# The first routed expert of an attention and two-MoE kernel: nine token tiles loaded by slot, the last three placed by matrix products

## The diff under test

The slots of expert 0 are loaded as soon as the first nine tiles are scattered. The rows of the last three tiles are placed beside them: each tile's rows, split into high and low parts, are multiplied by a matrix that VectorE makes, with a 1 where a row's count equals the slot number and the row chose expert 0. These products and the transposes of the nine tiles' rows are summed in the same PSUM banks, one for each of the three feature blocks. The last three tiles are scattered behind that, the slots of expert 0 are loaded a second time for their gates and token numbers, and expert 1's slots are transposed in the last output tile of expert 0. The unused products are cut from 69 to 4. The order of work for group 2 and for the last tiles in the last domain block moves as well, the counts per expert are built up in two steps, and the first pair of routed experts is taken out of the loop. The diff, cut to its core:

```diff
+    FIRST_SLOT_STEPS = (1, 3, 5)
-    WARM_SHORT, WARM_COLS, WARM_GAP, WARM_LONG = 150, 24, 6, 50
+    WARM_SHORT, WARM_COLS, WARM_GAP, WARM_LAST = 150, 24, 6, 4
+        ps_slots = (bank[7], bank[3], bank[4])
...
+            sp.wait_ge(scattered, 16 * (TILES - NT))
+            load_slots(0, 0)
+
             sp.wait_ge(scattered, 16 * TILES)
+            sp.wait_ge(xs_psum, KT)
             load_slots(0, 0)
             load_slots(1, 1)
...
+            def place_rows(t):
+                n = t - (TILES - NT)
+                pe.wait_ge(slots_marked, n + 1)
+                pe.wait_ge(rows_lo_done, n + 1)
+                for k in range(KT):
+                    for low, rows in enumerate(tile_rows(t)):
+                        mm = pe.matmul(ps_slots[k][:, 0:CAP], rows[:, k * P:(k + 1) * P], tile_slots(t),
+                                       start=(n == 0 and low == 0), stop=(n == NT - 1 and low == 1), skip_group_check=True)
+                    if n == NT - 1:
+                        mm.then_inc(xs_psum, 1)
+
+            def place_loaded():
+                for n in range(NT):
+                    pe.wait_ge(x_slot_in[0][n], 16)
+                for k in range(KT):
+                    for n in range(NT):
+                        pe.matmul(ps_slots[k][:, n * P:(n + 1) * P], x_slot[0][:, n, k * P:(k + 1) * P], ident[:],
+                                  is_transpose=True, start=False, stop=False, skip_group_check=True)
...
-                    if c and n == 1 and f == 4:
+                    if c and (n, f) == ((0, 6) if c == LAST1 else (1, 4)):
                         count_earlier(c - 1)
-                    if c == LAST1 and n == 2:
-                        if f == 0:
-                            transpose_y(TILES - 3)
-                        if f == 2:
-                            transpose_y(TILES - 2)
-                        if f in (3, 4):
-                            logits(TILES - 6 + f)
+                    if c == LAST1:
+                        if (n, f) in ((1, 3), (2, 2)):
+                            transpose_y(TILES - 4 + n)
+                        if (n, f) in ((1, 7), (2, 5)):
+                            logits(TILES - 4 + n)
...
             count_earlier(LAST1)
             transpose_y(TILES - 1)
-            warm_routes(3)
+            place_rows(TILES - 3)
+            count_last(False)
             logits(TILES - 1)
-            count_last(False)
-            warm_routes(4)
+            place_rows(TILES - 2)
             count_last(True)
-            pe.matmul(ps_all, ones[:], one_hot[:].rearrange("p t e -> p (t e)"), start=True, stop=True).then_inc(all_ready, 1)
-            warm_routes(WARM_LONG)
+            place_loaded()
+            place_rows(TILES - 1)
+            warm_routes(WARM_LAST)
...
-            for n in range(NT):
-                transpose_slots(0, 0, n)
-                warm_routes(4)
...
+                def slots_there(f, k, low):
+                    if first and f == 0:
+                        pe.wait_ge(xs_done if low else xs_hi_done, k + 1)
...
                     for f in range(FT):
+                        if first and n == 0 and f in FIRST_SLOT_STEPS:
+                            transpose_slots(1, 1, FIRST_SLOT_STEPS.index(f))
...
+            def rows_to_hi(t):
+                act.wait_ge(dup_done, t + 1)
+                act.activation(tile_rows(t)[0], acc[:, t, 0:XD], ACT.Copy).then_inc(rows_hi_done, 1)
...
+            def rows_to_lo(t):
+                hi, lo = tile_rows(t)
+                dve.wait_ge(rows_hi_done, t - (TILES - NT) + 1)
+                dve.tensor_tensor(lo, acc[:, t, 0:XD], hi.bitcast(F32), ALU.subtract).then_inc(rows_lo_done, 1)
+
+            def mark_slots(t):
+                n = t - (TILES - NT)
+                dve.tensor_scalar(tile_slots(t), place[:], ps_count(t, t + 1)[:, 0, 0:1], hit[:, n:n + 1],
+                                  ALU.is_equal, ALU.mult).then_inc(slots_marked, 1)
...
                 for n in range(NT):
                     if c == LAST1 and n == 2:
+                        rows_to_lo(TILES - 3)
                         choose_expert(LAST1, 0)
                         choose_expert(LAST1, 1)
+                        route(dve.tensor_tensor(hit[:, 0:2], below[:, 0:2, 0], first[:, 0:2], ALU.is_equal))
+                        rows_to_lo(TILES - 2)
+                        gates_of(LAST1)
                     add_y(g, NT * c + n, n, prob[:, NT * c + n, e:e + 1])
...
-            for n in range(NT):
-                slots_to_lo(0, 0, n)
-            routed(0, 0, False)
+            for k in range(KT):
+                dve.wait_ge(xs_hi_done, k + 1)
+                dve.tensor_tensor(xs_lo[0][:, k, :], ps_slots[k][:, 0:CAP], xs_hi[0][:, k, :].bitcast(F32),
+                                  ALU.subtract).then_inc(xs_done, 1)
+            slots_of(LAST1)
+            routed(0, 0, False, first=True)
```

More of the change, by code:

```diff
@@ L99, in build_kernel @@
     PE_TILES = [NT * c + DOT_TILES for c in range(BLOCKS1 - 1)] + list(range(TILES - NT, TILES))
-    WARM_SHORT, WARM_COLS, WARM_GAP, WARM_LONG = 150, 24, 6, 50
+    WARM_SHORT, WARM_COLS, WARM_GAP, WARM_LAST = 150, 24, 6, 4
     TILE_ORDER = (2, 1, 0)
-    GROUPS = [range(NT * c, NT * (c + 1)) for c in range(LAST1)] + [range(TILES - NT, TILES - 1), [TILES - 1]]
+    GROUPS = [range(NT * c, NT * (c + 1)) for c in range(LAST1)] + [range(TILES - NT, TILES - 1), range(TILES - 1, TILES)]
+    PLACES = [slice(0, NT)] * LAST1 + [slice(0, NT - 1), slice(NT - 1, NT)]
     assert STAGE == KT * PF + PK * X and TAIL * 2 == P and BLOCKS1 == PIECES
@@ L233, in build_kernel @@
         ps_h, ps_y = bank[0:3], bank[3:6]
-        ps_all = bank[5][:, 0:TILES * E2]
+        ps_all = bank[5][:, 0:E2]
+        ps_slots = (bank[7], bank[3], bank[4])
         ps_yt = (bank[7], bank[0], bank[1])
@@ L242, in ps_count @@
         def ps_count(t, end):
-            where = bank[4][:, 0:E2] if t == TILES - 1 else bank[6][:, (TILES + t) * E2:(TILES + end) * E2]
-            return where.rearrange("p (t e) -> p t e", e=E2)
+            return bank[6][:, (TILES + t) * E2:(TILES + end) * E2].rearrange("p (t e) -> p t e", e=E2)
         def spread_bank(i, r, half):
@@ L251, in spread_bank, with slots_loaded, tile_rows, tile_slots @@
             return ps_first if isinstance(i, int) and (i, r, half) == (0, 2, 0) else ps_misc
+        def slots_loaded(e, par):
+            return 8 * e + (8 if par else 32)
         def xs_bank(e, par, n):
-            if isinstance(e, int) and e == 0:
-                return bank[7 - n]
             return bank[7 - (par + n) % 2]
+        def tile_rows(t):
+            n = t - (TILES - NT)
+            return xt_hi[:, n, 2 * BLOCK:3 * BLOCK], xt_lo[:, n, 2 * BLOCK:3 * BLOCK]
+        def tile_slots(t):
+            return xt_hi[:, t - (TILES - NT), 3 * BLOCK:4 * BLOCK]
         gates_in = sem("gates_in")
@@ L331, in build_kernel @@
         meta_done = sem("meta_done")
+        rows_hi_done = sem("rows_hi_done")
+        rows_lo_done = sem("rows_lo_done")
+        slots_marked = sem("slots_marked")
         xs_psum = sem("xs_psum")
@@ L569, in _, with up @@
                 attend(UNITS // 4 - 1, r, last_chunk=True)
-            def up(g, w, xh, xl, before_tile, rows=BLOCK):
+            def up(g, w, xh, xl, before_tile, rows=BLOCK, before_x=lambda f, k, low: None):
                 for f in range(FT):
@@ L662, in count_last @@
                 else:
-                    for s in range(t):
-                        pe.matmul(ps_count(t, TILES).rearrange("p t e -> p (t e)"), ones[:], one_hot[:, s, :],
-                                  start=(s == 0), stop=False, skip_group_check=True)
+                    pe.wait_ge(slots_marked, NT - 1)
+                    for where in (ps_count(t, TILES).rearrange("p t e -> p (t e)"), ps_all):
+                        for s in range(t):
+                            pe.matmul(where, ones[:], one_hot[:, s, :], start=(s == 0), stop=False, skip_group_check=True)
@@ L727, in transpose_slots, with routed @@
                 mm.then_inc(xs_psum, 1)
-            def routed(e, par, last, more):
+            def routed(e, par, last, more, first=False):
                 def ready(f):
-                    if not last and f in SLOT_STEPS:
+                    if not last and not first and f in SLOT_STEPS:
                         transpose_slots(e + 1, 1 - par, SLOT_STEPS.index(f))
-                    if f == 0:
+                    if f == 0 and not first:
                         pe.wait_ge(xs_done, 3 * e + 3)
@@ L786, in routed_pair, with next_pair @@
                 for par in range(2):
-                    routed(e + par, par, isinstance(e, int) and par == 1, more[par])
-            with pe.Fori(0, E2 // 2 - 1) as i:
-                routed_pair(2 * i)
+                    routed(e + par, par, isinstance(e, int) and e + par == E2 - 1, more[par], isinstance(e, int) and e + par == 0)
+            def next_pair():
                 for k in range(E2 - 2):
```

(126 more changed lines are left out.)

57 lines of the change are left out of this document (31 added, 26 removed).

## The program it belongs to

```python
x = attn_out.transpose(0, 2, 1, 3).reshape(1536, 320)
# domain experts
for e in range(4):
    h = np.maximum(x @ w1[e], 0.0)          # 320 -> 1024
    out += p[:, e:e + 1] * (h @ w2[e])      # 1024 -> 320
# routed experts; x is now the output above, capacity is 384
expert_idx = np.argmax(x @ w_gate, axis=1)
for i in range(N):
    e = expert_idx[i]
    if counts[e] < capacity:
        disp[e, counts[e]] = x[i]; pos[i] = counts[e]
        counts[e] += 1; keep[i] = True
h = np.maximum(np.einsum('ecd,edf->ecf', disp, w1), 0.0)
y = np.einsum('ecf,efd->ecd', h, w2)
for i in range(N):
    if keep[i]:
        out[i] = gate_w[i] * y[expert_idx[i], pos[i]]
```

## Where the time went without the edit

| what | before |
|---|---|
| median time of 3 runs | 599.28 us |
| lowest and highest of them | 596.26 and 1157.31 us |
| span of the profiled execution | 609.6 us |
| TensorE (PE) busy | 596.7 us, 98% of the span |
| VectorE (DVE) busy | 306.2 us, 50% |
| ScalarE (ACT) busy | 215.0 us, 35% |
| GpSimd (POOL) busy | 199.4 us, 33% |
| share of PE in the chain that ended last | 87% |

### Profiler output for the unedited kernel

One profiled execution on the slowest core, in us unless ns is written; L12 is line 12 of the kernel. 1 busy time (PEld: TensorE's weight loads), 2 busy tenths in 40 slices (PEclk: granted clock), 3 DMA queues, 4 the chain that ended last, 5 costly groups with the idle time before them and its releaser, 6 DMA issues.

```text
span 609.6 us, 10939 instructions
## 1 busy us (share of the span) xinstructions
PE 596.7 (98%) x4081; PEld 587.4 (96%) x4081; DVE 306.2 (50%) x700; ACT 215.0 (35%) x469; POOL 199.4 (33%) x221
## 2 busy tenths in 40 slices
PE   9999999999999999999999999999999998999996
PEld 9999998999999999999999999999989998899996
DVE  8455876223323322332332335876644498965472
ACT  6424575213312311321331231231305385646341
POOL 4243648111101101101110110242241567775461
PEclk9657999999999999999999999999989998999999
DMA  8743653981011011101101100111124657664400
GB/s 234 182 127 110 183 206 122 360 331 48 0 47 48 4 43 47 47 1 47 47 0 47 47 13 37 48 52 75 48 73 136 227 161 247 230 235 161 144 16 16
DMA packets 21699, 64.78 MB, mean 106 GB/s; under 512 B 3354, under 2 KB 11267, under 8 KB 21536
## 3 DMA queue, kind: packets, MB, share of 16 engines
q1 hardware_dynamic: 19744, 60.24, 30.9%
q0 software_dynamic: 1920, 4.07, 1.8%
HBM read 53.42 MB, written 13.01 MB: 109 GB/s over the span
## 4 chain that ended last, share of the span: by engine, by line
PE 87%; ACT 3%; DVE 3%; DMA 2%; issue 2%; POOL 1%; SPq 0%; POOLq 0%; DVEq 0%; ACTq 0%
PE bank L583 27%; PE bank L598 9%; PE bank L600 9%; PE bank L599 9%; PE bank L586 4%; PE bank L585 4%; PE bank L539 4%; PE bank L755 3%; PE bank L754 3%; PE bank L753 3%; PE bank L493 2%; PE bank L670 2%; PE bank L482 2%; PE bank L527 2%; PE bank L519 1%
## 5 line engine op out<-in xcount | busy, mean ns | idle before, releaser
L877 ACT ACTIVATE h_hi<-bank 128x384 fp32r<-128x384 f32 x192 | 94.7, 493 | 304.9 <-PE bank L586 304.9
L1336 DVE SCALAR_TENSOR_TENSOR h_lo<-bank,h_hi 128x384 fp32r<-128x384 f32 x192 | 105.8, 556 | 113.8 <-ACT h_hi L877 113.2
L990 POOL TENSOR_TENSOR w_lo_odd<-stage,w_hi_odd 128x512 fp32r<-128x512 f32 x24 | 31.3, 1303 | 147.0 <-DVE w_hi_odd L1286 119.6
L990 POOL TENSOR_TENSOR w_lo_even<-stage,w_hi_even 128x512 fp32r<-128x512 f32 x24 | 32.3, 1345 | 119.0 <-DVE w_hi_even L1286 105.4
L583 PE MATMUL bank<-xt_hi,w_hi_even 128*128 (+2 forms) x192 | 64.7, 337 | 3.2 <-DVE h_lo L1336 2.1
L583 PE MATMUL bank<-xt_hi,w_hi_odd 128*128 128x384 f32 (+2 forms) x192 | 63.2, 329 | 1.3 <-DVE h_lo L1336 1.3
L583 PE MATMUL bank<-xt_hi,w_lo_even 128*128 (+2 forms) x192 | 63.1, 329 | 0.0
L583 PE MATMUL bank<-xt_lo,w_hi_even 128*128 (+2 forms) x192 | 63.1, 329 | 0.0
L583 PE MATMUL bank<-xt_lo,w_hi_odd 128*128 128x384 f32 (+2 forms) x192 | 61.8, 322 | 0.0
L583 PE MATMUL bank<-xt_hi,w_lo_odd 128*128 128x384 f32 (+2 forms) x192 | 61.8, 322 | 0.0
L1345 DVE SCALAR_TENSOR_TENSOR acc<-bank,prob,acc 128x320 f32 (+1 forms) x36 | 19.9, 552 | 81.6 <-PE bank L600 81.6
(11 more groups left out here) (213 smaller groups left out, 1392.2 us busy)
## 6 DMA issues: line engine op xcount, KB each, us to landing
stage<-w_moe SPq DMA_DIRECT2D x48, 704.0 KB, 4.1
kvq<-kvq_tok SPq DMA_DIRECT2D x10, 516.0 KB, 4.6
slot_rows<-empty_row SPq DMA_DIRECT2D x1, 4632.0 KB, 23.2
x_slot<-slot_rows SPq DMA_DIRECT2D x24, 193.0 KB, 4.2
qk_pair<-qk_pair_t SPq DMA_DIRECT2D x24, 192.0 KB, 3.5
sig<-o_tok SPq DMA_DIRECT2D x4, 480.0 KB, 5.0
out<-empty_row SPq DMA_DIRECT2D x2, 960.0 KB, 19.7
wg_rows<-w_gate_rows SPq DMA_DIRECT2D x1, 1280.0 KB, 9.6
```

The source lines that it names most:

```text
L877: act.activation(h_hi[:, f, :], ps_h[f % 3][:, 0:BLOCK], ACT.Relu).then_inc(h_hi_done, 1)
L990: return pool.tensor_tensor(w1_lo[w][:, :, cols], raw1[:, 0:2, :], w1_hi[w][:, 0:2, cols].bitcast(F32), ALU.subtract)
L1336: dve.scalar_tensor_tensor(h_lo[:, f, :], ps_h[f % 3][:, 0:BLOCK], 0.0, h_hi[:, f, :].bitcast(F32), ALU.max, ALU.subtract).then_inc(h_done, 1)
```

## Measured

The edit hardly moved the run time (-0.47%).

| what | before | after |
|---|---|---|
| median time of 20 runs | 599.22 us | 593.53 us |
| lowest of them | 595.88 us | 591.95 us |
| span of the profiled execution | 609.6 us | 590.7 us |
| time of that execution | not given | 592.4 us |
| ratio of times | | 0.9953, 95% interval [0.9932, 0.9974] |

The ratio stands for 599.22 x 0.0047 = 2.8 us, between 1.6 and 4.1; the medians of all 20 runs differ by 5.7 us, the lowest times by 3.9. The ratio leaves out the slowest executions of either kernel, which have a lower mean granted clock, as the profiled one of before has (0.62 from 20 to 60 us, in the attention, which the change doesn't touch; its first domain block starts at 93.3 us, that of the kernel after at 78.7), so its span isn't compared, only stretches behind the attention.

The account below looks back on a forecast made before the run. TensorE was taken to bound this stretch except for 16.6 us at the turn to the routed experts. Arithmetic of 8.3 us, 0.6 for low parts and 1.4 for half clock moved the start from 462.8 to 456.7: 592.7 us, range 587.5 to 598.

Parts of the forecast that it names:

- The serial path: Between last domain and first routed product: tile 11's routing, scatter, reload and transposes take 16.6 us; scatter and reload leave it.
- arithmetic of 8.3 us: From 446.4 us, accumulation, transposes, placing products, counts, logits and a copy replace the old path, ending at 454.7 us.
- the nine earlier tiles: Last scatter at 445.72 us plus 6.1 us to the transpose: there at 452 even unmoved, so they don't set the path.
- VectorE's last accumulation: At the turn to the routed experts: pushed back by new VectorE work, 0.8 us, first term of the arithmetic.
- The 0.6 us for the three low parts: At the first routed expert's start: the three low parts pace the first tile by 0.6 us more.
- the half clock of before: TensorE's 1.2 GHz dip at 450 to 451 us now falls on useful products, costing about 1.4 us.
- the 6.1 us summed: At the turn: the start of the first routed expert is worth 456.7 us instead of 462.8.
- saving 6 to 7 us: Whole kernel: the earlier start of the routed experts saves this much of 599.28 us, just over 1%.
- an unlikely case: First two routed experts: losing 5 us in each gives about 603 us; slower by over 2% had chance 0.02.
- late reload of slots: Second routed expert: the late slot reload, with weights queued behind it, stalls it; 5 us lost in the unlikely case.
- half clock carried into expert 0: First routed expert: the sparse chain holds TensorE at half clock into it; 5 us lost in the unlikely case.

Follow-up runs that it names:

- the early slots: The changed kernel without the scatter of the last three tiles' rows and the wait for it; one execution, 597.92 us beside 607.06 for before.

## Looking back

### Why the time fell, and by less than forecast

The forecast was 592.7 us, 6 to 7 us less. The median is 593.53 us, but by the comparison the change is worth 2.8 us (1.6 to 4.1), by the traces 4.3. The mechanism of the gain was right and the direction too; the sum lacked a term, and that the median lies so near the forecast is in good part luck: it rests on medians that differ by 5.7 us where the fast executions differ by 2.8. The main cause of the shortfall is a pause of 2.50 us of TensorE in the second routed expert (expert 1), which hangs on where a jump lies in the code.

**The serial path: right, and the gain even undersized.** The forecast was that scatter, landing, reload and transposes of the last tile leave the path, that arithmetic of 8.3 us takes their place, and that the nine earlier tiles are there in time. The stretch from the last hidden block of the domain experts to the first of the routed ones fell from 31.94 to 24.44 us, by 7.50, and it is 24.43 to 24.45 us in all four other kernels that were built from the changed one. Nothing shows a cost of taking out 65 of the 69 unused products: the granted clock stayed at 1.00. With only the first pair of experts taken out of the loop, and the old path kept, that stretch was 33.3 us (some of it at half clock) and the time 1.0052 of before [0.9993, 1.0111]: the shorter path is what makes the kernel faster.

**The terms of that sum.** The arithmetic took 8.8 us instead of 8.3: VectorE's last accumulation, put at 0.8, held TensorE's next transposes back until 433.60 us, 1.6 us after the last domain product. The 0.6 us for the three low parts wasn't seen: from the first routed product to the first hidden block it took 1.64 us, and 1.70 before. And the forecast let the half clock of before (granted clock 0.50 from 450 to 451 us) fall on the placing products, at 1.4 us. In the kernel after the granted clock is 1.00 through the whole chain, in which TensorE is busy for 7.75 of 9.00 us, and the same in the four other kernels with this chain. This is the larger part of why the stretch came out better than the 6.1 us summed. Why the clock didn't fall here wasn't tested.

**The step that failed: "saving 6 to 7 us" took the rest of the kernel as unchanged.** What the change does to expert 0 and expert 1 was a term put at nothing. The only loss behind the turn was priced for an unlikely case, and as data coming late: the late reload of slots with weights queued behind it, half clock carried into expert 0. Neither happened: no wait of TensorE names the slots, and the granted clock is 1.00 from 442 to 452 us. What came is a pause of 2.50 us in expert 1 that is put down to issue, 13 products behind a jump over the code of the three-tile case; a load of code runs in it. Three kernels that execute the same TensorE products show that it hangs on the jumps and on the layout of the code: without the jumps in the first pair the pause is gone (expert 1 12.51 us instead of 14.99); with 64 products put into a branch that is never taken it is gone too (12.60), and the median is 591.0 us; with 16 it is 4.08 us, at the first product behind the jump, and the median is 596.39. The reading that fits all of this is that TensorE doesn't have the code yet, and that where the jump happens to lie sets how much of the wait shows. It isn't late data: with the slots of expert 1 loaded 8.7 us earlier the pause was 2.7 us.

In all three kernels with a pause, the product behind it starts 4.2 to 4.4 us after the jump (464.03 to 468.28 in the change, 472.4 to 476.67 with 16 products, 468.47 to 472.89 with the early slots), and 2.4 to 2.6 us after an instruction packet; in the change 13 products covered the first 1.75 us of this. The Trainium skill, "Runtime: NRT & Kernel Launch", section "Instruction fetch mechanics", says that code is refilled in blocks of 16 KiB, ahead in sequence only, and that a taken branch out of the window held stalls. The trace agrees with the blocks (27 instruction packets of queue q8, 0.44 MB, so 16 KB each) and with the stall; what the page doesn't price, the runs do.

A packet alone isn't the sign: with the 64 products one came 1.4 us after the first product behind the jump too, in the kernel before 0.5 us after it (486.05 and 485.59 us), and neither paused. The DMA engines were full (share 0.98 to 1.01) in all three pauses, and as full with the 64 products, without one. Whether idle DMA engines would shorten the 4.2 us was not tested.

The change made the pause possible by moving code: it lays the code of the first pair out a second time, and ahead of it takes 65 products out and puts others in. Which of these moves matters was not separated; with the old path and the unrolled pair there was no pause, but the jumps lie elsewhere again there.

**A smaller miss: expert 0 takes 0.60 us longer.** GpSimd's scatter of the last three tiles now runs under the routed expert until 447.5 us. VectorE's share of the weights, then side by side with GpSimd's, took 2.22 us instead of 0.42, and a hidden block came 0.50 us late. Without that scatter the operation took at most 1.06 us, no block was late and expert 0 took 22.49 us instead of 22.81. The other 0.10 us is the transposes of expert 1's slots: 0.98 us among the hidden blocks before, 1.08 in the last output tile now.

So: 7.50 won at the turn, less 2.46, 0.60 and 0.12 given back, is 4.3 us. That lies just above the interval of the comparison of times (1.6 to 4.1, middle 2.8); the lowest times differ by 3.9 us. Where the last 1.5 us between the traces and the middle of the comparison go isn't shown.

### What to carry to other kernels

When a change takes a wait off a bound engine, the sum isn't finished at the end of that wait: look at what the next microseconds relied on, and list the jumps in the code that the engine runs there. On an engine that is busy all the time, the same data-dependent jump over a long branch cost 0, 2.5 or 4.1 us here, by the layout of the code alone, so a forecast for a kernel with such jumps needs an allowance of this size. It is found by an "issue" row in the waits, in the middle of a block where no semaphore is waited for; an instruction packet beside it fits, but packets come without a pause too. Where the case is known, straight code takes it away; a branch of another length has to be measured: 64 products in a branch that is never taken removed the pause and 16 made it longer.

### What the runs showed of the hardware

- In the three kernels with a pause behind the jump, the product behind the pause starts 4.2 to 4.4 us after the jump. In the change the instruction packet starts between 465.80 and 465.85 us, 1.8 us after the jump, with 16 products between 474.10 and 474.15, 1.7 us after it, with the early slots between 470.50 and 470.55, 2.0 us after it; the product follows 2.4 to 2.6 us behind the packet. The DMA engines were full each time (share 0.98 to 1.01), so how long it would take with idle DMA engines stays open.
- A pause of 4.1 us was followed by half clock (granted 0.50, 1.2 GHz, from 477.6 to 481 us); a pause of 2.5 us wasn't (granted 1.00 from 468.3 to 480 us).
- A VectorE operation on 64 x 256 elements took 0.42 us where GpSimd was idle or scattering, and 2.22 us beside a GpSimd operation on the same weights.
